# VectorE's low half of bank 1 ahead of the fourth clamp, and SyncE's key copies ahead of the output shifts

### What is the reference?

```python
q_bits = (np.einsum('bhsd,dk->bhsk', q, proj) > 0)      # 6 bits, the same for k
q_bucket = np.sum(q_bits * powers, axis=-1)
mask = q_bucket[:, :, :, None] == k_bucket[:, :, None, :]
scores = scale * np.matmul(q, k.transpose(0, 1, 3, 2))
scores = np.where(mask, scores, -1000000000.0)
scores = scores - np.max(scores, axis=-1, keepdims=True)
attn = np.exp(scores)
attn = attn / (np.sum(attn, axis=-1, keepdims=True) + 1e-09)
return np.matmul(attn, v).astype(np.float32)
...
h = x @ w_in                       # first feed-forward stage, d_ff 2048
g = h - np.tanh(h)
g @ w_out
...
out += p[:, e:e + 1] * (np.maximum(x @ w1[e], 0.0) @ w2[e])   # 4 experts
```

### Which lines change?

On VectorE, the low half of bank 1 goes in front of the clamp of the fourth tile; bank 2's stays behind it. In the first head it is instead the low half of bank 3 that goes in front of the clamp of the fifth tile. On SyncE, `spread_beside` goes in front of `shift_part`, the copies of the output parts into `x_f32` and `pv_other`. No operation is added or removed.

```diff
@@ SyncE, pair @@
+                        if exists(h + 2):
+                            spread_beside(h + 2, b)
                         if not at_zero(h):
                             shift_part(h - 1, 1 - b, it if b == 1 else it - 1)
-                        if exists(h + 2):
-                            spread_beside(h + 2, b)
                         if exists(h + 3):
                             load_q(h + 3)
@@ VectorE, pair @@
                         more = not (last and b == 1)
+                        if first and qt == 3:
+                            rest_turned(h, 2)
+                        if not first and qt == 2:
+                            rest_turned(h, 1, only=1)
                         if not (last and t == TILES - 1):
                             ahead = (t + 1) % TILES
                             clamp(i + 1, ahead, slot_of(ahead // QT, ahead % QT, first and qt < QT - 1,
@@
-                        if first and qt == 2:
+                        if qt == 2:
                             rest_turned(h, 1, only=2)
-                        elif not (first and qt == 0):
+                        elif not (first and qt in (0, 3)):
                             rest_turned(h - (qt == 0), (qt - 1) % QT)
```

### What does the profiler show before the change?

How to read it: one execution, slowest core, us unless ns; L and a number is a source line. 1 busy time by engine, 2 the same in 40 slices (tenths; PEclk the granted TensorE clock), 3 DMA queues, 4 the chain that set the end, 5 groups by cost and what they waited for, 6 DMA issues and landing times.

```text
span 979.1 us, 16198 instructions
## 1 busy us (share of the span) xinstructions
PE 972.3 (99%) x5407; PEld 906.1 (93%) x5407; DVE 672.8 (69%) x1128; ACT 460.5 (47%) x851; POOL 430.8 (44%) x373
## 2 busy tenths in 40 slices
PE   8999999999999999999999999999999999999998
PEld 6999999999999999999989898998989889898997
DVE  8998898898946565475985656565565655656555
ACT  7888888897444343445543223223332232322321
POOL 5567779897474553744543313133131330413100
PEclk9999999999999999999999999999999999999999
DMA  6676766652001020010110101101002010010002
GB/s 155 167 180 178 183 167 168 179 154 69 22 22 65 1 64 22 22 45 20 39 49 22 44 22 44 43 21 43 21 22 64 21 43 21 21 65 21 22 21 109
DMA packets 50843, 65.12 MB, mean 67 GB/s; under 512 B 5360, under 2 KB 32672, under 8 KB 50800
## 3 DMA queue, kind: packets, MB, share of 16 engines
q1 hardware_dynamic: 50512, 64.29, 23.2%
q10 hardware_dynamic: 240, 0.20, 0.1%
q0 software_dynamic: 48, 0.10, 0.0%
HBM read 43.87 MB, written 3.19 MB: 48 GB/s over the span
## 4 chain that ended last, share of the span: by engine, by line
PE 97%; DVE 1%; DMA 1%; ACT 0%; issue 0%; ACTq 0%; SPq 0%; DVEq 0%
PE ps L1708 36%; PE ps L1731 27%; PE ps L1739 14%; PE ps L1657 7%; PE ps L1627 6%; PE ps L1638 6%; PE ps L1589 2%; DMA q_lo<-k_st 1%; DVE pT_lo L1180 0%; DVE prob L1173 0%; PE ps L1598 0%; PE ps L1834 0%; ACT L821 0%; DVE k_hi L1283 0%; ACTq L251 0%
## 5 line engine op out<-in xcount | busy, mean ns | idle before, releaser
L1708 PE MATMUL ps<-xq_hi,wu_hi 128*128 128x384 f32 x672 | 225.8, 336 | 0.0
L1708 PE MATMUL ps<-xq_lo,wu_hi 128*128 128x384 f32 x672 | 225.7, 336 | 0.0
L1708 PE MATMUL ps<-xq_hi,wu_lo 128*128 128x384 f32 x672 | 225.4, 335 | 0.0
L1392 DVE SCALAR_TENSOR_TENSOR acc<-ps,p_norm,acc 128x512 f32<-128x512 f32 x179 | 134.1, 749 | 98.6 <-PE ps L1731 98.1
L688 POOL TENSOR_TENSOR wu_lo<-wu_raw,wu_hi 128x768 fp32r<-128x768 f32 (+1 forms) x46 | 100.6, 2208 | 219.0 <-ACT wu_hi L894 219.0
L1731 PE MATMUL ps<-wd_hi,g_hi 128*128 128x512 f32 x382 | 150.1, 393 | 0.0
L1731 PE MATMUL ps<-wd_lo,g_hi 128*128 128x512 f32 x382 | 150.0, 393 | 0.0
L1731 PE MATMUL ps<-wd_hi,g_lo 128*128 128x512 f32 x382 | 149.0, 390 | 0.0
L1708 PEld LDWEIGHTS ps<-xq_hi,wu_lo 128*128 128x128 f32 x672 | 126.3, 188 | 4.3 <-DVE hb L1350 0.6
L1708 PEld LDWEIGHTS ps<-xq_lo,wu_hi 128*128 128x128 f32 x672 | 126.2, 188 | 4.2
L1708 PEld LDWEIGHTS ps<-xq_hi,wu_hi 128*128 128x128 f32 x672 | 126.3, 188 | 0.0
(11 more groups left out here) (135 smaller groups left out, 1743.4 us busy)
## 6 DMA issues: line engine op xcount, KB each, us to landing
wu_raw<-in_w SPq DMA_DIRECT2D x64, 128.0 KB, 2.6
wd_raw<-in_w SPq DMA_DIRECT2D x16, 512.0 KB, 3.4
q_raw<-in_qT SPq DMA_DIRECT2D x28, 192.0 KB, 3.5
k_raw<-in_kT SPq DMA_DIRECT2D x28, 192.0 KB, 3.4
wu_raw<-in_w_in SPq DMA_DIRECT2D x32, 128.0 KB, 2.4
wd_raw<-in_w_out SPq DMA_DIRECT2D x8, 512.0 KB, 3.6
v_raw<-in_vP SPq DMA_DIRECT2D x16, 192.0 KB, 2.8
inv_rows<-inv_dram SPq DMA_DIRECT2D x16, 192.0 KB, 3.2
```

The source lines that it names most:

```text
L1392: dve.scalar_tensor_tensor(out=part_of, in0=source, scalar=scale, in1=part_of, op0=ALU.mult, op1=ALU.add).then_inc(down_taken, 1)
L1708: mm = pe.matmul(to, w[:, wslot, k, :], x[:, xslot, k, :], start=start and k + m == 0, stop=k == 1 and m == 2, skip_group_check=not start)
```

### What were the times without the change?

| | us |
|---|---|
| time, median of 3 (lowest to highest) | 981.36 (981.05 to 981.78) |
| the profiled execution, its own time | 980.96 |
| its span | 979.1 |
| TensorE matmul busy | 972.3 (99%) |
| VectorE busy | 672.8 (69%) |
| ScalarE busy | 460.5 (47%) |
| GpSimd busy | 430.8 (44%) |
| share of TensorE in the chain that ended last | 97% |

### What did the forecast say?

The prediction took TensorE to bound the attention, so only waits could be won back: 981.36 - 0.5 (bank 1's low half) - 0.5 (key copy) = 980.4 us, with a range of 979.2 to 982.2 us.

### Faster or slower?

The kernel needs nearly the same time, 0.39% more.

| | before | after |
|---|---|---|
| time, median of 6 (lowest to highest), us | 981.20 (980.60 to 981.78) | 984.93 (983.46 to 986.63) |
| ratio to before, 95% interval | | 1.0039 (1.0029 to 1.0049) |
| span of the profiled execution, us | 979.1 | 983.0 |
| TensorE in the chain that ended last | 97% | 93% |
| GpSimd in that chain | not among its shares | 2% |

The change made the kernel slower by 3.7 us. Lines after the diff have moved in the file: the hash is now L1593 (L1589), the scores L1631 (L1627), the transposes L1642 (L1638), the weighting L1661 (L1657).

What follows compares the result with a forecast made beforehand.

Steps and rivals of the forecast that it cites:

- the sentence on the two shifts: On SyncE: the shifts go a little later behind the key copy, with no reader in a hurry; no cost counted.
- The key copy: On SyncE: issued 1 us sooner, it should land before TensorE asks, winning back the one wait of 0.5 us.
- The low half of bank 1: Made before the fourth clamp, it removes 0.03 us from the third tile's transposes: 15 heads x 0.03 = 0.5 us.
- VectorE catches up: On VectorE: fourth clamp 0.5 us later, 0.3 us of slack stays; work before the fifth clamp same in sum.
- The way to slower: Fourth exponential slips with the clamp, ScalarE moves output later, TensorE stands 0.2 us in 15 heads: 3 us, 984.4 us.

### Why was the prediction wrong?

I forecast 980.4 us, with a chance of 0.09 for slower by over 0.2%. The kernel took 984.93 us against 981.20, 3.7 us slower.

**The main cause.** SyncE issues the copies of the output parts (the shifts) behind the key copy, and the key copy may not be issued before GpSimd has rounded the keys. GpSimd then adds the shifted parts. It reached that sum about 4.2 us after its rounding; the shift that it needs was issued 0.2 to 0.5 us after the rounding before the change and 1.2 us after it now, and takes 3.3 us or more to land. So GpSimd's wait for it grew from 0.4 us in all to 6.6 us. Between 130 and 200 us GpSimd was busy for 65.46 of 70 us already in the kernel before, so it stayed late. Three heads took 14.24, 13.84 and 14.15 us instead of about 13.55 (1.6 us). With the weight loads issued late as well, the 512 KB load of down weights then stood close in front of the last head's hash copies, for one of which TensorE waited 1.8 us. SyncE's move alone made the kernel slower by a ratio of 1.0032 (983.98 us against 980.39). With that move kept and only GpSimd's sum put 1.5 us later in its order, the ratio was 0.9995; in the whole change, the same edit brought it from 1.0039 to 1.0008; and in the kernel before it did nothing (1.0000). With the load alone moved behind the hash copies, the 1.8 us wait went and the three slow heads stayed (ratio 1.0013).

**The step that failed.** It is the sentence on the two shifts, "The shifts go a little later, and I see no reader of theirs in a hurry": a cost put at nothing. Their reader is GpSimd's sum, and it was in a hurry. In the kernel before, the shift landed 0.1 to 0.5 us ahead of the sum in five pairs of heads and was waited for in a sixth, so a delay of 0.7 us or more had no room. The times were at hand: the shift was issued at 183.45 us and the sum began at 187.25, right behind GpSimd's work ahead of it. And GpSimd could not make up for a wait: it was 44% busy over the whole span, but 94% between 130 and 200 us. The waits of TensorE do not show such a reader, and in the kernel before GpSimd's own wait for it was 0.4 us and looked harmless.

**The key copy.** The forecast was that it would land in time if it was issued 1 us sooner, and so win back 0.5 us. That was right: it was issued 0.03 us after the rounding instead of 0.9 to 1.2, its median time to landing was 2.6 us instead of 3.6, and TensorE's wait is gone. The price was read too low from one trace. With the old order the recorded waits came to 0 to 1.2 us in the traces, and heads 2 to 14 took 176.2 to 177.9 us; with the new order and GpSimd's sum later they took 175.9 to 176.2 us. With the down weights' load later and bank 1 in front in the middle heads too, the whole kernel was 1.0 us faster than before (ratio 0.9989, 0.9980 to 0.9998).

**The low half of bank 1.** The forecast was that the transposes of the third tile hide a wait of 0.03 us in each head, which bank 1's low half ahead of the fourth clamp removes. The wait was there and it went. With the old order, one transpose in each of the 12 heads between 40 and 205 us took over 300 ns (up to 316 in the kernel before); with the new order none took over 280. What it gave is less sure. In heads 2 to 14 it is 0.2 to 0.3 us in single traces (175.9 us against 176.2 with GpSimd's sum later in both), where 13 heads x 0.03 are 0.4 us, and with bank 1's half in front in the 14 middle heads only, the ratio was 0.9999 (0.9990 to 1.0008).

**VectorE catches up.** The forecast was that the later fourth clamp costs nothing, in 15 equal heads. This was right in the middle heads (13.50 to 13.57 us where no copy was late) and wrong in the last. The last head makes no next hash, so bank 1 is not rounded yet when the clamp could run; VectorE stood 1.02 us for ScalarE, and the stretch to the next stage took 23.93 us instead of 23.43. The first head's own move was in the change and not in the sum: it put the fifth clamp later and that head took 11.44 us instead of 10.85. All of VectorE's part has a ratio of 1.0015 (1.0006 to 1.0024).

**The way to slower.** The figure given for it, 984.4 us, came near the measured time by luck: TensorE did not stand for a late clamp in 15 heads. The range, 979.2 to 982.2 us, would just have held VectorE's part alone (982.15 us) and did not hold SyncE's.

What stays open: the start of the kernel, ahead of all that was changed, differs between executions in the wait for the first keys (0.2 to 2.0 us in the traces), and the feed-forward stages by 1 us in single traces (752.9 to 754.1 us). That is why changes of 0.5 us could be seen in a stretch of a trace and not in the times.

### What carries over to other kernels?

When a queue issues copies in one order, moving one ahead moves the others back: for each of them look up the reader, on whichever engine it stands, and how long that reader can wait, in the stretch where it is busiest and not over the whole span. Look up also what the copy that moved ahead has to wait for, since all that stands behind it now waits for that too (here for GpSimd's rounding of the keys). An engine off the critical path that is 94% busy for a while passes a wait on from head to head until it reaches TensorE, and may shift other transfers into each other on the way. And a reordering that is right in the steady loop has to be checked in the first and the last turn on its own, where the neighbours that filled the idle time are missing.

### What was not expected of the hardware?

The copy of 192 KB into `k_hi` took 3.2 us from issue to landing in the stretch of the kernel before, where a 512 KB load was issued 4.4 us ahead of it on the same queue. It took 6.3 us where that load was issued 3.1 us ahead, and 3.1 us where the load was moved behind it. The 512 KB of up weights stood ahead in all three. The profile has no name for the wait that it caused and calls its releaser "issue". The Trainium skill, "Perfetto Trace Analysis", section "Optimization Strategy", advises to find the semaphore behind such a gap and to check the source for the dataflow; here the code named the copy, and its landing at 213.3 us matched the score's start at 213.38.
